# Head 1's queries cut in three pieces, and the expert layers' steps regrouped around their last tile

### Which function is being tuned?

```python
q_pool = q.reshape(B, H, S // 2, 2, D).mean(axis=3)
scores = np.matmul(q_pool, k.transpose(0, 1, 3, 2)) / np.sqrt(D)
attn = softmax(scores) @ v

# layer 1, of x = attn's tokens: one expert for each token, up to capacity (288)
h = np.maximum(np.einsum('ecd,edf->ecf', disp, w1), 0.0)
out[i] = gate_w[i] * np.einsum('ecf,efd->ecd', h, w2)[expert_idx[i], pos[i]]

# layer 2: only tokens with x @ w_skip > 0, no capacity, residual added
y[mask] = gate_w[mask, None] * (np.maximum(xc[mask] @ w1[e], 0.0) @ w2[e])
out[do_compute] = xc + y
```

### What does the change do?

Head 1's cut does its last subtraction in three pieces (middle tile, first 512 columns, rest), and the scores of tiles up to the middle one wait for their piece. In the expert layers the steps of TensorE and GpSimd start at another place of the round, so that the last tile's hidden product has no turn of a following x behind it, and GpSimd loads x of tile t+2 ahead of the store of tile t. VectorE fills two of the four pieces of `wright` before it copies y and two after. The last y product's first half goes to the bank of x, its second to that of y. Of the keep-busy matmuls at the end of layer 1 some are gone.

```diff
         kq_loaded = [sem(f"kq_loaded_{i}") for i in range(2)]
-        kq_step, kq_cut = sem("kq_step"), sem("kq_cut")
+        kq_step, kq_cut, second_cut = sem("kq_step"), sem("kq_cut"), sem("second_cut")
         v_loaded = [sem(f"v_loaded_{i}") for i in range(2)]
...
 
-        def fill_right(eng, copy, k, m, expert, slot, filled):
-
-            for part in range(PARTS):
+        def fill_right(eng, copy, k, m, expert, slot, filled, parts=range(PARTS)):
+
+            for part in parts:
                 eng.wait_ge(w_loaded[k][part], expert * 16 + (E * m + 1) * 16)
...
 
-        def cut_kq(ops, eng, par, kcols, qcols, step, n, done, settle):
+        def cut_kq(ops, eng, par, kcols, qcols, step, n, done, settle, mid=None):
 
...
             eng.wait_ge(step, n * 4 + 4)
+            if mid is not None:
+                middle = slice(QMID, QMID + 2 * P)
+                ops.tensor_tensor(QT[par][:, 1, middle], qraw[par][:, 0, middle], QT[par][:, 0, middle].bitcast(F32),
+                                  ALU.subtract).then_inc(mid, 1)
+                first, rest = slice(0, QMID), slice(QMID + 2 * P, QC)
+                ops.tensor_tensor(QT[par][:, 1, first], qraw[par][:, 0, first], QT[par][:, 0, first].bitcast(F32),
+                                  ALU.subtract).then_inc(mid, 1)
+                eng.wait_ge(mid, 2)
+                settle()
+                qcols = rest
             ops.tensor_tensor(QT[par][:, 1, qcols], qraw[par][:, 0, qcols], QT[par][:, 0, qcols].bitcast(F32), ALU.subtract
...
                 settle()
-                cut_kq(nc.gpsimd, pool, par, slice(0, B * S), slice(0, QC), kq_step, h - 1, kq_cut, settle)
+                cut_kq(nc.gpsimd, pool, par, slice(0, B * S), slice(0, QC), kq_step, h - 1, kq_cut, settle,
+                       second_cut if isinstance(h, int) and h == 1 else None)
 
...
 
-                def count_before(t):
-
-                    if isinstance(t, int):
-                        return {0: 0, 1: m, 2: 1 + 2 * m}[t]
-                    return t * (2 + m) - 3
-
-                def step(t, first=False):
-                    count = count_before(t)
+                def step(t):
+                    count = t * (2 + m) + (m - 1)
+                    load_x(t + 2, count + 1)
                     if m == 1:
-                        load_residual(t, count + 1)
-                    if not first:
-                        store_y(t - 1, count + (1 + m))
-                    load_x(t + 2, count + (2 + m))
+                        load_residual(t + 1, count + 2)
+                    store_y(t, count + (2 + m))
 
...
                 load_x(1, 0)
-                step(0, first=True)
+                if m == 1:
+                    load_residual(0, 1)
+                load_x(2, 0)
                 pool.wait_ge(rows_ready, m + 1)
...
                     pool.wait_ge(out_filled, 16)
-                step(1)
-                with pool.Fori(2, NSLOT) as t:
-                    with pool.If(t < rest + 2):
+                if m == 1:
+                    load_residual(1, 2)
+                store_y(0, 1 + 2 * m)
+                with pool.Fori(1, NSLOT - 1) as t:
+                    with pool.If(t < rest + 1):
                         step(t)
...
                     store_y(rest + 1, done + 1)
-                pool.wait_ge(x_loaded, rest * 16 + 64)
+                pool.wait_ge(x_loaded, rest * 16 + 48)
                 settle()
...
                         pe.wait_ge(first_cut[1], 2)
+                elif isinstance(h, int) and h == 1 and t < MID + 1:
+                    pe.wait_ge(second_cut, 1 if t == MID else 2)
                 else:
...
                     slot = pe.snap(ring_slot(SECOND, m, expert))
-                    wait(pe, y_copied, t)
                     for half in range(2):
+                        if half == 1:
+                            wait(pe, y_copied, t)
                         for c in range(FC):
...
                             at = c * DM + half * 2 * P
-                            mm = product(SECOND, HT, (Y_BANK, X_BANK)[half], c, slice(at, at + 2 * P), slot,
+                            mm = product(SECOND, HT, (X_BANK, Y_BANK)[half], c, slice(at, at + 2 * P), slot,
                                          c == 0, c == FC - 1, 2 * P)
...
 
-                def turn_y():
-
-                    for i in range(2):
-                        pe.wait_ge(ylast_copied, i + 1)
-                        for c in range(2 * i, 2 * i + 2):
-                            mm = pe.transpose(bank(YT_BANK + i)[:, c * P:(c + 1) * P], ylast[:, c * P:(c + 1) * P], ident[:, 0:P])
-                        mm.then_inc(y_turned, 1)
+                def turn_y(i):
+
+                    pe.wait_ge(ylast_copied, i + 1)
+                    for c in range(2 * i, 2 * i + 2):
+                        mm = pe.transpose(bank(YT_BANK + i)[:, c * P:(c + 1) * P], ylast[:, c * P:(c + 1) * P], ident[:, 0:P])
+                    mm.then_inc(y_turned, 1)
 
...
 
-                def step(t, first=None):
-                    hidden_product(t, first)
-                    if first:
-                        pe.wait_ge(gates_found, m + 1)
-                    else:
-                        y_product(t - 1)
+                def step(t):
                     turn_x(t + 1)
                     turn_hidden(t)
+                    hidden_product(t + 1)
+                    y_product(t)
 
...
                 keep_busy(3, HID_BANK + 1)
-                step(0, first=own)
-                step(1)
+                hidden_product(0, own)
+                pe.wait_ge(gates_found, m + 1)
+                step(0)
                 with pe.Fori(0, (NSLOT - 2) // GROUP) as g:
...
                         with pe.Fori(0, GROUP) as i:
-                            t = pe.snap(g * GROUP + (i + 2))
-                            with pe.If(t < rest + 2):
+                            t = pe.snap(g * GROUP + (i + 1))
+                            with pe.If(t < rest + 1):
                                 step(t)
+                turn_hidden(rest + 1)
                 last_y_product(rest + 1)
                 if m == 0:
-                    keep_busy(2, HID_BANK + 1)
-                    turn_y()
-                    keep_busy(2, HID_BANK + 1)
+                    turn_y(0)
+                    keep_busy(1, HID_BANK + 1)
+                    turn_y(1)
                     next_logits()
...
                     act.wait_ge(y_half_[0], 1)
-                    nc.scalar.copy(ylast[:, 0:2 * P], bank(Y_BANK, 2 * P)).then_inc(ylast_copied, 1)
+                    nc.scalar.copy(ylast[:, 0:2 * P], bank(X_BANK, 2 * P)).then_inc(ylast_copied, 1)
                     act.wait_ge(y_done_[0], rest + (2 + START))
-                    nc.scalar.copy(ylast[:, 2 * P:4 * P], bank(X_BANK, 2 * P)).then_inc(ylast_copied, 1)
+                    nc.scalar.copy(ylast[:, 2 * P:4 * P], bank(Y_BANK, 2 * P)).then_inc(ylast_copied, 1)
                     for i in range(2):
...
                     following = right_slot(dve, SECOND, m, t + 1)
+                    dve.wait_ge(y_done_[m], t + (START + 1))
+                    fill_right(dve, nc.vector.tensor_copy, SECOND, m, *following, w2_right_[m], range(0, 2))
                     copy_y(m, t)
-                    fill_right(dve, nc.vector.tensor_copy, SECOND, m, *following, w2_right_[m])
+                    fill_right(dve, nc.vector.tensor_copy, SECOND, m, *following, w2_right_[m], range(2, PARTS))
                     if m == 0:
...
                     dve.wait_ge(y_half_[1], 1)
-                    nc.vector.tensor_tensor(orow[:, 0:2 * P], bank(Y_BANK, 2 * P), res[:, 0:2 * P], ALU.add).then_inc(orow_half, 1)
+                    nc.vector.tensor_tensor(orow[:, 0:2 * P], bank(X_BANK, 2 * P), res[:, 0:2 * P], ALU.add).then_inc(orow_half, 1)
                     dve.wait_ge(y_done_[1], rest + (2 + START))
-                    nc.vector.tensor_tensor(orow[:, 2 * P:4 * P], bank(X_BANK, 2 * P), res[:, 2 * P:4 * P], ALU.add
+                    nc.vector.tensor_tensor(orow[:, 2 * P:4 * P], bank(Y_BANK, 2 * P), res[:, 2 * P:4 * P], ALU.add
                                             ).then_inc(y_copied_[1], 1)
```

### What does the profiler show before the change?

How to read it: one execution, slowest core, us unless ns; L and a number is a source line. 1 busy time by engine, 2 the same in 40 slices (tenths; PEclk the granted TensorE clock), 3 DMA queues, 4 the chain that set the end, 5 groups by cost and what they waited for, 6 DMA issues and landing times.

```text
span 591.5 us, 12772 instructions
## 1 busy us (share of the span) xinstructions
PE 572.7 (97%) x3623; PEld 354.0 (60%) x3624; DVE 324.0 (55%) x991; ACT 271.8 (46%) x448; POOL 185.1 (31%) x165
## 2 busy tenths in 40 slices
PE   8999999999999999998999999999999999999994
PEld 7878888888888888783333333333683333333333
DVE  6867676767676767565245755766683220422111
ACT  5757566756675667502444334441101444444410
POOL 3777819090908300011110221222312222222223
PEclk9999999999999999999999999999999999999998
DMA  8989816731630162018999679653659799831111
GB/s 189 313 198 250 198 41 155 171 75 40 153 86 1 40 213 112 19 39 321 423 347 384 246 310 352 241 216 103 261 179 323 253 307 326 326 127 45 46 54 63
DMA packets 37261, 111.59 MB, mean 189 GB/s; under 512 B 6036, under 2 KB 10644, under 8 KB 36160
## 3 DMA queue, kind: packets, MB, share of 16 engines
q1 hardware_dynamic: 33152, 99.01, 52.1%
q0 software_dynamic: 4080, 12.22, 5.9%
HBM read 102.66 MB, written 12.06 MB: 194 GB/s over the span
## 4 chain that ended last, share of the span: by engine, by line
PE 74%; DMA 11%; issue 5%; DVE 3%; POOL 3%; SPq 2%; DVEq 1%; POOLq 1%
PE psum L957 31%; PE psum L740 13%; PE psum L787 11%; PE psum L754 11%; DMA w1ring<-in_moe_w_dram 5%; PE psum L944 3%; DMA w2ring<-in_moe_w_dram 3%; DMA qraw<-in_q_dram 2%; PE psum L803 2%; DMA xraw<-moe_in,idx_x 1%; PE psum L863 1%; POOL KT L363 1%; SPq L422 1%; DVE wright L348 1%; PE psum L959 1%
## 5 line engine op out<-in xcount | busy, mean ns | idle before, releaser
L957 PE MATMUL psum<-w1ring,XT 128*64 x304 | 134.5, 595 | 1.4 <-issue 0.8
L957 PE MATMUL psum<-w2ring,HT 128*64 x336 | 133.8, 552 | 1.3 <-DVE wright L348 1.3
L959 PE MATMUL psum<-wright,XT 128*64 128x512 f32 x304 | 134.5, 595 | 0.0
L959 PE MATMUL psum<-wright,HT 128*64 128x512 f32 (+1 forms) x336 | 133.8, 552 | 0.0
L1240 DVE TENSOR_SCALAR_CACHE_REDUCE probs<-psum 128x384 f32<-128x384 f32 x204 | 103.4, 551 | 7.1 <-PE psum L740 4.9
L740 PE MATMUL psum<-KT,QT 128*128 128x384 f32 x480 | 102.3, 351 | 2.7 <-POOL QT L369 1.3
L957 PEld LDWEIGHTS psum<-w2ring,HT 128*64 128x64 f32 x336 | 45.8, 137 | 83.2 <-issue 79.1
L1076 ACT ACTIVATE probs<-probs,nmax 128x1152 f32<-128x1152 f32 x72 | 90.7, 1261 | 8.3 <-DVE nmax L1243 6.9
L957 PEld LDWEIGHTS psum<-w1ring,XT 128*64 128x64 f32 x304 | 40.1, 137 | 80.3 <-issue 80.3
L740 PEld LDWEIGHTS psum<-KT,QT 128*128 128x128 f32 x480 | 80.4, 188 | 7.6 <-issue 4.3
L754 PE MATMUL psum<-ident,probs 128*128 128x128 f32 x648 | 82.1, 273 | 0.2 <-DVE PT L1248 0.2
(11 more groups left out here) (161 smaller groups left out, 563.7 us busy)
## 6 DMA issues: line engine op xcount, KB each, us to landing
w1ring<-in_moe_w_dram SPq DMA_DIRECT2D x64, 512.0 KB, 7.2
w2ring<-in_moe_w_dram SPq DMA_DIRECT2D x64, 512.0 KB, 7.2
qraw<-in_q_dram SPq DMA_DIRECT2D x30, 288.0 KB, 10.6
kraw<-in_k_dram SPq DMA_DIRECT2D x14, 576.0 KB, 9.6
V<-in_v_dram SPq DMA_DIRECT2D x8, 576.0 KB, 4.1
moe_in<-zero SPq DMA_DIRECT2D x9, 256.0 KB, 3.1
wnext<-in_next_w_dram SPq DMA_DIRECT2D x1, 2304.0 KB, 17.1
out_dram<-moe_in SPq DMA_DIRECT2D x1, 2304.0 KB, 9.3
```

Of the source, the lines that this page charges most:

```text
L957: pe.matmul(psum[0:GRAIN, b, 0:width], lhs[:, c * P:c * P + GRAIN], left, start=first, stop=last, skip_group_check=True)
L959: return pe.matmul(psum[GRAIN:P, b, 0:width], lhs[:, c * P + GRAIN:(c + 1) * P], wright[k][:, cols], start=first, stop=last, skip_group_ch ...
```

### How long did it take before?

| | before |
|---|---|
| median of 3 runs | 592.0 us (591.96 to 592.11) |
| profiled execution, its own time | 593.29 us |
| span of its profile | 591.5 us |
| granted TensorE clock, mean | 0.997 of full |
| busy: TensorE, VectorE, ScalarE, GpSimd | 97%, 55%, 46%, 31% |

### Faster or slower?

New time over old: 1.010, so slower.

The changed kernel takes 599.7 us (median of 6 runs, 598.8 to 601.0) beside 592.1 us for the kernel before, measured with it (6 runs, 592.0 to 595.2). By the medians it is 7.6 us slower; the ratio of the two kernels' runs is 1.010 with a 95% interval of 1.008 to 1.012, which is 6.0 us (4.6 to 7.3). The profiled execution took 601.03 us with a span of 599.3 us.

What follows compares the result with a forecast made beforehand. TensorE, busy 97% of the span, was taken as the bound, so only its idle stretches and tails where another engine ends last could give time: 592.0 - 1.25 (front) - 0.75 (second layer's end) = 590.0 us, range 588.9 to 591.3.

Steps and rivals of the forecast that it cites:

- VectorE does the same work in another order: End of the first expert layer: reordering VectorE's work leaves the chain to the logits copy unchanged, 0 us.
- 2.49 / 2 = 1.25 us: End of the second layer: y's copy comes this much later, behind two of four pieces.
- I expect nothing from that: Inside the expert layers: loops starting at another place of the same order of work change nothing.
- The front term: Before head 1's middle scores: TensorE's whole 1.26 us wait for GpSimd's subtraction goes and lasts through attention, -1.25 us.
- The end of the first layer: Chain over VectorE's row products and skipped loop turns to the logits copy at 428.69: no gain, 0.
- the saved turn of x: End of the first layer: TensorE saves about 0.5 us, but beside the VectorE chain, so it gives 0.
- The end of the second layer: GpSimd's last chain: y's copy 1.25 us later, empty x load of 2.09 us gone, some tenths held; sum -0.75 us.
- the empty gather: End of the second layer: GpSimd's empty x load between the store and the last one goes, saving 2.09 us.
- the skipped loop turns: End of the second layer: they end near 583.7 us, and the last store goes out 0.8 us earlier.
- The way to a slower time: Expert loops: 17 turns each costing TensorE 0.2 us of branch and register loads add 3.4 us, ending near 593.4; slower 0.05.

### Why was the prediction wrong?

The prediction was 590.0 us, 2 us faster. The kernel measured 599.7 us beside 592.1 us, 7.6 us slower by the medians (6.0 us by the ratio of 1.010). The main cause is one line's order: VectorE now fills two pieces of the right grain's second matrix ahead of the copy of y, and whenever the next tile has another expert whose weights are still on their way, y waits for that transfer. (The right grain is the second half of a tile of 128 tokens; its weights are copied into a buffer of their own.) With y copied first again and the rest of the change kept, the kernel takes 590.8 us, a ratio of 0.996 (0.994 to 0.997) instead of 1.010. With only the wait kept (VectorE waits for the two pieces ahead of y but copies nothing earlier) the ratio is 1.008 (1.006 to 1.010), so the wait makes 7.1 of the 8.4 us between the two. The other 1.3 us are within the intervals; that the earlier copies cost anything is not shown.

**The step that failed** is "VectorE does the same work in another order", priced by the copies alone, 2.49 / 2 = 1.25 us, together with "I expect nothing from that" for the inside of the layers. Work ahead of a wait and work behind it are not the same work. The piece is not ready when the engine comes to it: before the change, at the y of the first layer's second tile, VectorE stood 6.42 us for the next expert's transfer until 314.71 us, with y already copied at 307.60. After the change y is done at 306.96 and its copy starts at 315.06. Behind it, in GpSimd's order, come the store of y (309.17, now 316.64) and the gather of x for a later tile (311.27, now 318.74), and TensorE idles 2.09 us before it can turn that x. It happens three times, at each point where the wait is long (y copied at 315.06, 364.06 and 511.25 us), with 0.99 + 2.09 + 1.54 + 0.76 + 1.78 = 7.2 us of idle TensorE (the 0.99 and 0.76 ahead of a product for y, the rest ahead of a turn of x) and some 1.7 us lost to a lower granted clock. From VectorE's start on the first tile's y to its start on the last but one, the inside of the layers, the changed kernel takes 291.5 us and the kernel before 282.6, 8.9 us more. TensorE's waits in that stretch rose by 7.2 us (3.8 to 11.0), and the lower clock makes the rest.

The hint stood on the page of the kernel before: the row of these copies (L348, from w2ring) has 50.4 us busy and 23.0 us idle ahead of it, released by the DMA of the second matrix. That idle time was harmless where it stood, and the change put something that the pipeline needs behind it. The Trainium skill, "Trainium Architecture — The Big Picture", section "Inside one NeuronCore", says that each engine has its own instruction stream and that engines meet only through semaphores; the trace agrees: with only the wait put ahead of y's copy, the copy started at 315.38 us, some 8.6 us after y was done, though it needs nothing of the transfer that VectorE waited for.

**The copies by themselves** are not what hurts inside the layers. With two stand-in copies of the same size ahead of y, and no wait, the inside took 283.8 us beside 282.0 us with y copied first and 291.5 us in the changed kernel. That kernel's time, 597.6 us, was more than the 593.5 us at most that was expected of a kernel without the wait. In its profiled execution (595.6 us) the time goes elsewhere: TensorE waits 2.2 and 2.3 us at the last tiles of the two layers, where the stand-ins delay real weights, and its granted clock is 0.50 for 2 us behind each. Some 1.8 us between the medians are in no trace.

**The front term, 1.25 us,** had the right mechanism. TensorE's wait for head 1's middle queries is gone from the trace of the changed kernel, and head 1's scores start 1.25 us earlier counted from the start of GpSimd's cut (34.21 - 20.77 = 13.44 us, before 34.78 - 20.09 = 14.69). It lasts as well: from TensorE's first scores at about 10 us to the end of attention, three traces without the split cut take 243.2 to 243.4 us, and four with it 242.1 to 242.2 us, 1.2 us less. In the whole time it is not resolved: the query cut alone gave a ratio of 0.9989 (0.9970 to 1.0007). The start of the cut hangs on the load of the queries, and stood at 20.09, 20.45, 20.57 and 20.77 us in four profiled executions, a spread of half the gain.

**The end of the first layer, 0,** where the prediction put the saved turn of x beside the chain, held: 12.23 us from VectorE's start on y to the copy of the logits, before 12.42.

**The end of the second layer, -0.75,** held: VectorE's start on y to the last store 10.45 us, before 11.30, so -0.85 us, with y's copy 1.21 us later and the empty gather gone, as the prediction had it. (Its 583.7 us for the end of the skipped loop turns is 584.0 by its own rows, 584.83 - 2.09 + 1.25; measured, set back by the 8.79 us that the layers start their last tile later, it is 583.98.) With y copied first it is 583.44 - 573.15 = 10.29 us, because then VectorE's last half, behind TensorE, holds the store instead. With the regrouped steps alone the kernel measured a ratio of 0.9973 (0.9954 to 0.9993), -1.6 us, a little more than that term.

**The way to a slower time** that the prediction named, 0.2 us of loop cost at each new start of a round, did not occur: with the regrouped loops alone the inside of the layers takes 281.8 us, before 282.6.

### What carries over to other kernels?

When instructions of one engine change places, price them by what they wait for as well as by how long they run, and look up in the profile which releaser stands ahead of them: a wait that cost nothing at the end of a step delays, at the front, everything behind it. Here three copies of y came 6 to 8 us after y was done, and the inside of the layers grew by 8.9 us. An engine that evacuates a result others are waiting for should do it before it touches anything that hangs on a DMA; if work has to go first, let it be work whose inputs are certain to be there. And follow the delayed result through every in-order queue behind it: here it was an unrelated gather, issued behind the store, that stopped TensorE.

### What did the runs show of the hardware?

A short stall of TensorE can cost more than its length. In the changed kernel it idled 0.99 us until 316.4 and 2.09 us until 325.6, and the mean granted clock over the next 4.5 us was 0.63, that is partly at 1.2 and partly at 2.4 GHz. With only the wait kept it idled 1.85 and 2.31 us at these places, and the same stretch was at 0.62; with y copied first it was at 1.00. With two stand-in copies ahead of y, single stalls of 2.20 us (until 417.4) and 2.32 us (until 578.3) were followed by 2 us at 0.50.

Not every stall is charged. Waits of 1.54 and 1.78 us in the changed kernel, from 373.3 and from 519.7 us, left the granted clock at 1.00. So did the longest pair of all, 2.42 us until 318.9 and 2.78 us until 328.8, in the kernel before with two pieces filled ahead of y. The length of a stall alone does not decide it.

The Trainium skill, "TensorE: Matmul & The Clock Gate", "Part 1: The HAM clock gate", names these two levels of the gate and says that it goes to the lower one when TensorE has been idle. The traces agree on the levels (0.50 over a whole stretch of 2 us, 0.63 where a stretch holds both); each low stretch followed idle time, but not every idle time was followed by one.
